# Eight of sixteen attention units with q and p turned as 32x32 squares on VectorE, and p times v in products of 32 keys

## What was changed

In the eight shared units q is loaded from DRAM as 32x32 squares (runs of 32 elements, four transfers for a unit) straight into the tile `qT_one`, and VectorE turns the squares in place. Scores are made by six row tiles of 96, both heads' maxima, differences, exponentials and divisions are single instructions over 96 partitions, with the 72 keys padded to 96. VectorE turns p in 32x32 squares too, which leaves keys 32 by 32 on the partitions in three groups of rows. Nine small transfers from SBUF to SBUF (32, 32 and 8 keys, three copies of each) repeat pooled v on the three row groups (`v_rep`), and TensorE multiplies block by block: three key blocks, three row groups, two heads, 18 products of 192 columns, accumulated in three banks. ScalarE spreads the result from three banks. The values of a unit are pooled one turn earlier. A turn without new or old unit has no work, as before.

```diff
+SQUARE = 32
+QS = 3 * SQUARE
+CHUNKS = S // QS
+KEY_BLOCKS = (SQUARE, SQUARE, SP - 2 * SQUARE)
+KEYS = len(KEY_BLOCKS) * SQUARE
+X_BANKS = (0, 1, 4)
...
-        q_one = place("q_one", [QP, QR, 2, HD], F32)
-        k_one = place("k_one", [SP, 2, POOL * HD], F32)
+        qT_one = place("qT_one", [P, S], F32)
         v_one = place("v_one", [SP, 2, POOL * HD], F32)
-        pmax_one = place("pmax_one", [SROW, 2, NS], F32)
-        den_one = place("den_one", [SROW, 2, NS], F32)
-        pT_one = place("pT_one", [SP, 2, S], F32)
-        prob_one = [place("prob_one0", [SROW, NS, SP + 1], F32), None]
+        pmax_one = place("pmax_one", [QS, 2, CHUNKS], F32)
+        den_one = place("den_one", [QS, 2, CHUNKS], F32)
+        prob_one = place("prob_one", [QS, 2, CHUNKS, KEYS], F32)
+        p_squares = place("p_squares", [QS, 2, CHUNKS, KEYS], F32)
+        v_rep = place("v_rep", [QS, len(KEY_BLOCKS), 2, HD], F32)
+        kT_one = place("kT_one", [P, SP], F32)
         end_of_all = max(at[0], at_of["scratch"] + 3 * TB * 4)
         at[0] = at_of["z"]
-        qT_one = place("qT_one", [P, S], F32)
-        prob_one[1] = place("prob_one1", [SROW, NS, SP + 1], F32)
-        kT_one = place("kT_one", [P, SP], F32)
+        k_one = place("k_one", [SP, 2, POOL * HD], F32)
...
+        prob_keys = prob_one[:, :, :, 0:SP].rearrange("p h i s -> p (h i) s")
...
+        q_squares = q.rearrange("b (j h) (n t) (e x) -> (b j) h e t n x", h=2, t=SQUARE, x=SQUARE)
...
-                     SHARED: (p_copied, 2 * UNITS), SHARED + 1: (x_stored, UNITS)}
+                     SHARED: (x_stored, UNITS), SHARED + 1: (x_stored, UNITS)}
...
+        def load_squares(eng, u):
+
+            for h in range(2):
+                for e in range(2):
+                    first = (2 * h + e) * SQUARE
+                    eng.dma_start(qT_one[first:first + SQUARE, :].rearrange("t (n x) -> t n x", x=SQUARE),
+                                  q_squares[u, h, e]).then_inc(q_one_loaded, 16)
...
             def shared_values(t):
 
                 u, r, old, _ = turn_of(t)
-                if r == 1 and old and u - 1 > FIRST:
+                if r == 0 and old and u - 1 > FIRST:
                     pool_values(u - 1)
...
+            def copy_k(u):
+
+                act.wait_ge(qk_transposed, u + 1)
+                act.wait_ge(scored, 2 * u)
+                nc.scalar.activation(kT_one[:, :], ps[:, 1, K_COL:K_COL + SP], ACT.Copy).then_inc(qk_copied[0], 1)
+
+            def exp_pair(u):
+
+                act.wait_ge(shifted, 2 * u + 2)
+                nc.scalar.activation(prob_keys, prob_keys, ACT.Exp, scale=SCALE).then_inc(exped, 2)
+
+            def spread_x(u):
+
+                pair, (first, at) = unit(u) % PAIRS, cuts(u)
+                act.wait_ge(attended, u + 1)
+                for a, b in (at[0:2], at[1:3]):
+                    rows = x_rows(pair, first + a, b - a).rearrange("p (i g t) -> p g i t", g=3, t=SQUARE)
+                    cols = slice(a // QS * SQUARE, b // QS * SQUARE)
+                    for g, banks in ((slice(0, 2), ps[:, 0:2, cols]), (slice(2, 3), ps[:, X_BANKS[2]:X_BANKS[2] + 1, cols])):
+                        last = nc.scalar.activation(rows[:, g, :, :], banks.rearrange("p g (i t) -> p g i t", t=SQUARE),
+                                                    ACT.Copy, scale=1.0 / POOL)
+                last.then_inc(x_stored, 1)
+
+            def load_shared_k(u):
 
                 act.wait_ge(qk_transposed, u)
                 act.dma_start(k_in(u), k_src[u]).then_inc(k_one_loaded, 16)
-                for h in range(2):
-                    act.dma_start(q_in(u)[:, :, h, :], q_src[u, h]).then_inc(q_one_loaded, 16)
+
+            def load_shared_q(u):
+
+                act.wait_ge(scored, 2 * u)
+                load_squares(act, u)
+
+            def repeat_v(u):
+
+                act.wait_ge(v_pooled, len(V_BY_POOL) + u - FIRST + 1)
+                act.wait_ge(attended, u)
+                for b, n in enumerate(KEY_BLOCKS):
+                    for g in range(QS // SQUARE):
+                        act.dma_start(v_rep[g * SQUARE:g * SQUARE + n, b, :, :], v_one[b * SQUARE:b * SQUARE + n, :, 0:HD]
+                                      ).then_inc(v_rep_loaded, 16)
 
             def load_shared_v(u):
 
-                act.wait_ge(attended, u)
+                act.wait_ge(v_rep_loaded, 16 * 9 * (u - FIRST))
                 act.dma_start(v_in(u), v_src[u]).then_inc(v_one_loaded, 16)
 
             def shared_turn(t):
 
                 u, r, old, new = turn_of(t)
-                if r == 0:
+                if r == 0 and new:
+                    copy_k(u)
+                    if u + 1 < UNITS:
+                        load_shared_k(u + 1)
+                elif r == 1:
+                    if new:
+                        exp_pair(u)
                     if old:
-                        copy_p(u - 1, 0)
-                    if new:
-                        copy_qk(u)
-                        if FIRST < u < UNITS - 1:
-                            load_shared_qk(u + 1)
-                elif r == 1:
+                        repeat_v(u - 1)
+                elif r == 2:
                     if old:
-                        copy_p(u - 1, 1)
-                    if new:
-                        if u == FIRST:
-                            load_shared_qk(u + 1)
-                        for h in range(2):
-                            exp_scores(u, h)
-                elif old:
-                    store_x(u - 1)
+                        spread_x(u - 1)
+                    if new and u + 1 < UNITS:
+                        load_shared_q(u + 1)
                     if new and u > FIRST:
                         load_shared_v(u)
...
+            def shared_scores():
+                return ps[0:QS, 4:6, 0:CHUNKS * SP].rearrange("p h (i s) -> p h i s", i=CHUNKS)
+
+            def take_max(u):
+
+                dve.wait_ge(scored, 2 * u + 2)
+                nc.vector.tensor_reduce(pmax_one[:, :, :], shared_scores(), AX_X, ALU.max).then_inc(maxed, 2)
+
+            def shift(u):
+
+                dve.wait_ge(maxed, 2 * u + 2)
+                wait(dve, p_turned, u - FIRST)
+                highest = pmax_one[:, :, :].unsqueeze(3).broadcast_to([QS, 2, CHUNKS, SP])
+                nc.vector.tensor_tensor(prob_one[:, :, :, 0:SP], shared_scores(), highest, ALU.subtract).then_inc(shifted, 2)
+
+            def turn_q(u):
+
+                dve.wait_ge(q_one_loaded, 16 * 4 * (u - FIRST + 1))
+                nc.vector.transpose(qT_one[:, :], qT_one[:, :]).then_inc(q_turned, 1)
+
+            def turn_p(u):
+
+                dve.wait_ge(prob_ready, u + 1)
+                if u > FIRST:
+                    dve.wait_ge(attended, u)
+                nc.vector.transpose(p_squares[:, :, :, :].rearrange("p h i s -> p (h i s)"),
+                                    prob_one[:, :, :, :].rearrange("p h i s -> p (h i s)")).then_inc(p_turned, 1)
...
                 dve.wait_ge(prob_ready, u)
                 if u == FIRST:
-                    dve.wait_ge(eps_ready, 3)
-                for h in range(2):
-                    last = nc.vector.tensor_reduce(den_one[:, h, :], prob_rows(u, h), AX_X, ALU.add)
-                last.then_inc(den_step, 1)
+                    dve.wait_ge(eps_ready, 2)
+                nc.vector.tensor_reduce(d, prob_one[:, :, :, 0:SP + 1].rearrange("p h i s -> p (h i) s"), AX_X, ALU.add
+                                        ).then_inc(den_step, 1)
                 dve.wait_ge(den_step, 2 * u + 1)
                 nc.vector.reciprocal(d, d).then_inc(den_step, 1)
                 dve.wait_ge(den_step, 2 * u + 2)
-                for h in range(2):
-                    last = nc.vector.tensor_tensor(prob_of(u, h), prob_of(u, h),
-                                                   den_one[:, h, :].unsqueeze(2).broadcast_to([SROW, NS, SP]), ALU.mult)
-                last.then_inc(prob_ready, 1)
+                nc.vector.tensor_tensor(prob_keys, prob_keys, d.unsqueeze(2).broadcast_to([QS, 2 * CHUNKS, SP]), ALU.mult
+                                        ).then_inc(prob_ready, 1)
 
             def shared_turn(t):
 
...
 
-                u, r, _, new = turn_of(t)
-                if r == 1 and new:
-                    for h in range(2):
-                        take_max(u, h)
-                    for h in range(2):
-                        shift(u, h)
+                u, r, old, new = turn_of(t)
+                if r == 0:
+                    if old:
+                        turn_p(u - 1)
+                    if new:
+                        turn_q(u)
+                elif r == 1 and new:
+                    take_max(u)
+                    shift(u)
...
+            def transpose_k(u):
+
+                pe.wait_ge(x_stored, u if u == FIRST else u - 1)
+                pe.wait_ge(qk_copied[0], u)
+                pe.wait_ge(qk_copied[1], FIRST)
+                pe.wait_ge(k_pooled, u - FIRST + 1)
```

(109 more changed lines are left out.)

29 lines of the change are left out of this document (5 added, 24 removed).

## The computation

```python
q, k, v: (4, 8, 576, 64)            # batch, heads, sequence, head size
k_p = k.reshape(B, H, 72, 8, 64).mean(axis=3)
v_p = v.reshape(B, H, 72, 8, 64).mean(axis=3)
scores = np.matmul(q, k_p.transpose(0, 1, 3, 2)) / np.sqrt(64)
attn = np.exp(scores - np.max(scores, axis=-1, keepdims=True))
attn = attn / (np.sum(attn, axis=-1, keepdims=True) + 1e-09)
x = np.matmul(attn, v_p)            # then (2304, 512)
h = x @ moe_w_in                    # 512 -> 2048
x = np.where(h >= 1, h, np.where(h <= -1, 0, (h + 1) ** 2 / 4)) @ moe_w_out
h = x @ moe2_w_in
out = (np.maximum(h, 0) + np.log1p(np.exp(-np.abs(h)))) @ moe2_w_out
```

## The kernel as it stood

| | kernel before |
|---|---|
| median of 3 executions (lowest, highest) | 817.9 us (817.3, 832.15) |
| profiled execution, its own time | 817.74 us |
| its span in the trace | 815.9 us |
| TensorE matmul, busy | 805.7 us (99%) |
| TensorE weight load, busy | 783.8 us (96%) |
| VectorE, busy | 501.1 us (61%) |
| ScalarE, busy | 417.9 us (51%) |
| GpSimd, busy | 325.5 us (40%) |
| chain of work that ended last | TensorE 92% |
| granted TensorE clock, mean | 1.00 |

### One profiled run, no edit

One profiled execution on the slowest core, in us unless ns is written; L12 is line 12 of the kernel. 1 busy time (PEld: TensorE's weight loads), 2 busy tenths in 40 slices (PEclk: granted clock), 3 DMA queues, 4 the chain that ended last, 5 costly groups with the idle time before them and its releaser, 6 DMA issues.

```text
span 815.9 us, 12829 instructions
## 1 busy us (share of the span) xinstructions
PE 805.7 (99%) x4990; PEld 783.8 (96%) x4990; DVE 501.1 (61%) x585; ACT 417.9 (51%) x687; POOL 325.5 (40%) x317
## 2 busy tenths in 40 slices
PE   9999999999999999999999999999999999999998
PEld 8679999999999999999999999999999899999998
DVE  4966575552233397768798873333334788778763
ACT  4976665564445454434364654444445543544431
POOL 6867786665546530000010287667775300000000
PEclk9999999999999999999999999999999999999999
DMA  8947675674464797465560036665668997745844
GB/s 195 208 106 237 193 230 187 209 235 155 158 213 163 252 388 288 160 243 191 188 225 2 1 136 229 227 213 203 205 231 289 394 410 219 239 166 210 223 118 79
DMA packets 127805, 167.63 MB, mean 205 GB/s; under 512 B 56576, under 2 KB 116352, under 8 KB 123136
## 3 DMA queue, kind: packets, MB, share of 16 engines
q1 hardware_dynamic: 81640, 155.89, 55.7%
q10 hardware_dynamic: 46104, 10.92, 6.2%
HBM read 96.01 MB, written 70.78 MB: 204 GB/s over the span
## 4 chain that ended last, share of the span: by engine, by line
PE 92%; DMA 1%; POOL 1%; ACTq 1%; DVE 0%; issue 0%; ACT 0%; DVEq 0%
PE ps L1782 42%; PE ps L1706 25%; PE ps L1722 22%; PE ps L1653 1%; DMA v_raw<-in_v_dram 1%; PE ps L1608 1%; PE ps L1633 1%; ACTq L1077 1%; PE ps L1582 0%; POOL v_raw L713 0%; PE ps L1806 0%; DVE xs L1311 0%; POOL W L769 0%; POOL v_raw L716 0%; ACT y_out L1086 0%
## 5 line engine op out<-in xcount | busy, mean ns | idle before, releaser
L1782 PE MATMUL ps<-xs,Tm 128*128 128x384 f32 x1968 | 342.1, 334 | 2.0 <-DVE xs L1311 1.9
L1782 PEld LDWEIGHTS ps<-xs,Tm 128*128 128x128 f32 x1968 | 341.1, 188 | 2.6 <-DVE xs L1311 2.2
L1706 PE MATMUL ps<-xs,W 128*128 128x384 f32 x1152 | 207.7, 337 | 0.7 <-POOL W L769 0.7
L1706 PEld LDWEIGHTS ps<-xs,W 128*128 128x128 f32 x1152 | 198.5, 188 | 5.8 <-issue 4.1
L971 ACT ACTIVATE xs<-ops 128x768 fp32r<-128x768 f32 (+1 forms) x149 | 112.4, 824 | 156.6 <-PE ps L1782 150.9
L1311 DVE TENSOR_TENSOR xs<-ops,xs 128x768 fp32r<-128x768 f32 (+1 forms) x149 | 132.6, 950 | 0.5 <-ACT xs L971 0.4
L781 POOL TENSOR_TENSOR ops<-ops 128x384 f32<-128x384 f32 x48 | 63.1, 1314 | 135.7 <-DVE ops L1355 80.5
L1722 PE MATMUL ps<-Xo_t,Wo 128*128 128x384 f32 x576 | 108.3, 335 | 0.8 <-DVE u L1376 0.7
L1355 DVE SCALAR_TENSOR_TENSOR ops<-ps,t_a 128x768 f32<-128x768 f32 x48 | 45.9, 956 | 99.6 <-ACT t_a L989 97.6
L1722 PEld LDWEIGHTS ps<-Xo_t,Wo 128*128 128x128 f32 x576 | 100.4, 188 | 1.7 <-DVE u L1376 1.0
L987 ACT ACTIVATE t_a<-ps 128x768 f32<-128x768 f32 x48 | 39.1, 814 | 92.5 <-PE ps L1706 92.5
(11 more groups left out here) (108 smaller groups left out, 744.8 us busy)
## 6 DMA issues: line engine op xcount, KB each, us to landing
gops<-ops SPq DMA_DIRECT2D x48, 1344.0 KB, 6.0
ops<-gops SPq DMA_DIRECT2D x36, 1536.0 KB, 6.6
w_raw<-in_moe_w_in_dram SPq DMA_DIRECT2D x16, 512.0 KB, 7.0
t_raw<-in_moe_w_out_dram SPq DMA_DIRECT2D x6, 1024.0 KB, 12.0
X<-gops SPq DMA_DIRECT2D x11, 384.0 KB, 6.6
out_dram<-y_out ACTq DMA_DIRECT2D x88, 48.0 KB, 2.2
k_raw<-in_k_dram SPq DMA_DIRECT2D x8, 288.0 KB
q_raw<-in_q_dram SPq DMA_DIRECT2D x16, 144.0 KB, 6.1
```

The source lines that it names most:

```text
L1706: last = mm(banks[:, tb, :], W[:, slot, part, c, f * P:(f + 1) * P], x[:, x_part, at:at + TB], start=c == 0 and s == 0, stop=c == KC - 1 a ...
L1782: last = mm(banks[:, d, :], t[:, part, j, d * P:(d + 1) * P], g[:, g_part, at * TB:(at + 1) * TB], start=at == 0 and s == 0, stop=at == JJ ...
```

## On the chip

New time over old: 1.089, so slower.

The changed kernel took 889.9 us (median of 4, 886.5 to 898.3) beside 818.7 us for the kernel before (median of 4): 8.9% slower, ratio 1.089 with a 95% interval of 1.079 to 1.100. The ratios here leave out executions that fell into a slower state which this program has at times, as one of the kernel before at 832.2 us. The forecast was 820 us with a range of 808 to 833.

A forecast was written before the change was run, and what follows sets the result against it. The prediction took TensorE to bound the kernel where the change acts. Minus 7 us of TensorE work and about plus 9 us of new waits for the copies of v gave 820 us, within the noise of no change, range 808 to 833.

The forecast's parts named there:

- this wait and its chain: TensorE idle ahead of p times v until ScalarE's copies of v, issued behind the shifted scores, land; 7 to 17 us.
- the price of an issue: On ScalarE's queue, each of the nine copies of v takes up to 0.31 us to issue, less if small ones are quicker.
- TensorE's own work: A shared unit on TensorE falls from 3.9 to about 3.0 us, transposes removed; 0.9 us less, 7 us for eight.
- The open point: Products of p and v on TensorE: about 2.9 us if only heads overlap, 1.0 plus weight loads if row groups do; 1.5 taken.
- The sum of the wait: Last copy of v lands 5.5 to 7 us after the scores, TensorE wants it at 4.4; 1 to 2.5 us idle per unit.
- The loads of q and VectorE: Loads of q in runs of 128 bytes can hold VectorE, but have almost two hidden tiles of time; no cost added.
- The strongest way to the other side: In the shared units, row groups do not overlap and copies land 3 us late, adding about 4 and 21 us: 843 us.

## Afterwards

### Why the prediction was wrong

The forecast was 820 us, no change, and the measured time is 889.9 us, 8.9% more. The main cause is the nine small copies that repeat pooled v on three row groups: with these copies made for one unit and left out of the seven others, all else kept, the kernel took 825.0 us. The prediction had named this wait and its chain, and sized it at 7 to 17 us, "about plus 9 us" in its sum. It was worth some 65 us. The step that failed is the price of an issue: 0.31 us was taken for each, and 0.65 us was measured.

- **TensorE's own work.** The prediction gave the scores 1.2 to 1.4 us, the products 1.5 us and the saving 0.9 us for each unit. Measured at full clock: scores 1.17 us, products 1.22 us with their tail, saving 1.4 us (units follow one another in 15.4 us in place of 16.8 us where nothing waits). This term was right in kind and a little too small: about 11 us for eight units, where 7 were taken. The open point, whether products in different row groups overlap, came out as assumed: with all of them in one row group they took 3.14 us, near the 2.9 us that the prediction gave for that case. By the Trainium skill, "TensorE: Matmul & The Clock Gate", Part 3 on packing small matmuls, products whose operands start at different 32-partition strips run at the same time in the array. The trace agrees: 36 passes of 192 columns, 160 ns each at the slope between passes of 384 and of 192 columns in the kernel before (499 and 339 ns), would be 5.8 us in a row, and took 1.22 us.
- **The price of an issue: the step that failed.** It was taken as "up to 0.31 us" from the load of v, 144 runs of 2 KB. The copies, six of 64 and three of 16 runs of 256 bytes, took 0.68 us each in one traced unit and 0.65 us in the median, up to 1.44 us. Nine are 6.1 to 7.6 us, not 2.8. The prediction even said "less if small issues are quicker"; in the last unit the small ones took 0.72 to 0.73 us and the others 0.61 to 0.64 us. The trace before had nearer rows: the loads of q by the same queue, in runs of 256 bytes too, took 0.59 to 1.79 us to issue, median 0.65 us. The issues take that long on SyncE as well (6.08 us for nine), and with three copies in place of nine the kernel took 851.5 us. Two of these rows of the kernel before, from ScalarE's queue:

```profile
119.25 0.59 ACTq L917 DMA_DIRECT2D q_one<-in_q_dram  x1
...
119.88 0.65 ACTq L917 DMA_DIRECT2D q_one<-in_q_dram  x1
```

- **The sum of the wait.** The last copy was forecast 5.5 to 7 us behind the scores, from 2.2 us for maximum and difference, up to 2.8 us of issues and 2.2 us to landing. In one unit these were 2.5, 6.1 and 1.2 us: it landed 9.9 us behind the scores (111.4 to 121.2 us), and 13.4 us behind them in the slowest unit. So the issues are the term that was sized too small, and the landing, put too high, hid a little of it. The idle time ahead of the products was forecast at 1 to 2.5 us for a unit; it was 4.2 to 8.9 us, 52 us for eight.
- **What was not in the sum: the clock.** After a pause of 5.4 us the granted clock was 0.50, that is 1.2 GHz. The products then took 2.21 us for 1.22 us and the next tile 6.2 to 6.5 us for 4.44 us, about 3 us for each of six units and some 22 us for all eight. The prediction put this at nothing, though it forecast pauses. Its net price was less: with the pause filled by spare products the kernel took 888.3 us, since q was then late in its place and held VectorE; with v loaded ahead of q as well it took 877.3 us, and with that alone the ratio was 1.080 beside 1.089, intervals overlapping. Why the two are worth more together is not settled.
- **What stood behind the copies.** Each link that was shortened showed the next. With the copies on SyncE, as soon as v is pooled, the kernel took 855.7 us and now v was late (GpSimd waited 44.5 us for it, behind the loads of q in ScalarE's queue). In the changed kernel itself GpSimd waited 39.5 us too, but v was still pooled ahead of the copies in every unit. With the load of v on SyncE too it was 844.6 us, and SyncE's own waits stood ahead of the copies.
- **The sum again.** 52 us of pauses, about 22 us of slow clock and 4 us of other waits, less 11 us of saved work, make 67 us. In the two profiles the stretch from the first shared scores to the last shared products is 66 us longer (202.8 in place of 136.6 us), and the medians differ by 71 us. The few microseconds between are not accounted for.
- **The loads of q and VectorE.** The prediction said they have time enough. In the changed kernel that nearly holds: VectorE waited 30.6 us for q, and TensorE 3 us in all for VectorE. Once the copies were faster it no longer held: with copies and load of v on SyncE, ahead of the load of weights, VectorE waited 13.7 us for q in one unit and TensorE 5.2 us for VectorE.
- **The strongest way to the other side** was put at 843 us, with copies 3 us late and no overlap of row groups. The real lateness was 4.2 to 8.9 us, twice that on average, without the loss of overlap. A slowdown by over 2% had been given a chance of 0.14.

Moving the copies and both loads brought the change from 889.9 to 831.5 us (four transfers by way of DRAM, issued by SyncE ahead of its load of weights, v loaded by SyncE, q loaded a turn earlier), ratio 1.012, still slower than before. With the copies left out in all but one unit, q loaded and v pooled early, it was 821.2 us, ratio 1.0015. So with the copies nearly gone the change was level, no faster. What a version without any of the pauses would take was not reached; the 10 us of waits and slow clock left in that last version's profiled execution of 818.8 us say about 809 us, which is argued, not shown.

### What to carry to other kernels

Count transfers, not bytes, when an engine that also computes, or one with other duties in its order, has to issue them: here a copy of 16 KB or of 4 KB cost its queue about 0.65 us, so nine made 6 us on a path of 4.4 us, of which 2.5 us had gone before the first could be issued. Price an issue from the row whose run length and shape are nearest, and follow the loads that share its queue, because the late q and v were further chains hidden just behind the first. A pause of TensorE of 5.4 us was followed by about 3 us more at the slow clock. And where two chains end close together, a fix of one alone shows little.

### What the runs showed of the hardware

- Issuing a transfer from SBUF to SBUF took about 0.65 us whichever engine did it (ScalarE 6.12 us and SyncE 6.08 us for nine), while a load of 288 KB in runs of 2 KB took 0.31 us in the kernel before. Behind the four loads of q in the changed kernel the same load took 0.48 to 2.49 us, so the time is not one of shape alone. The Trainium skill, "DMA: Bandwidth & Descriptors", Rules for kernel authors, says that spreading transfers over engines only saves issue time; here that issue time was the matter, and moving it was worth 34 us (889.9 to 855.7 us).
- The four loads of q, 72 KB each in runs of 128 bytes, took 2.0 us to issue together at a quiet moment and 3.8 us at another. In one unit with copies and load of v on SyncE, VectorE still waited for them 7 us after the last was issued (85.9 to 93.0 us); a load of weights had been issued at 81.2 us and a store of 1.3 MB at 85.1 us. That these slowed the loads of q is not shown.
- Turning 32x32 squares on VectorE was cheap: 0.78 us for 128x576 and 1.37 us for 96x1152 elements.
- After a pause of TensorE of 1.35 us the granted clock fell to 0.51 in one unit and the next tile took 6.00 us for 4.44 us; after one of 1.44 us in the same trace it stayed at 1.00.
- The larger single instructions cost VectorE little: 1.05 us for the maxima of 96x864 elements, where the pair of 116x360 before it took 0.97 us in all. The multiply of p took 1.05 to 2.66 us.
